# Gate and value of a second feed-forward layer by 15 block products in place of 18

**Trace summary.** One profiled execution on the slowest core, in us unless ns is written; L12 is line 12 of the kernel. 1 busy time (PEld: TensorE's weight loads), 2 busy tenths in 40 slices (PEclk: granted clock), 3 DMA queues, 4 the chain that ended last, 5 costly groups with the idle time before them and its releaser, 6 DMA issues.

```text
span 1041.3 us, 22682 instructions
## 1 busy us (share of the span) xinstructions
PE 1004.4 (96%) x9540; PEld 842.7 (81%) x9540; DVE 485.7 (47%) x686; ACT 315.9 (30%) x628; POOL 463.0 (44%) x367
## 2 busy tenths in 40 slices
PE   4798999999999999999999999999999999999997
PEld 3787997888888888888888888888888888888886
DVE  7799886445535644644137425225234234144110
ACT  2353433223233322332343521322312322312212
POOL 7789886655655755654143322122222122222221
PEclk9999998999999999999999999999999999999999
DMA  6553542123422323230042300100100100100000
GB/s 244 194 177 114 153 138 85 69 70 106 128 71 69 100 72 104 81 118 4 28 172 91 107 1 1 61 1 1 61 1 1 60 1 1 61 1 1 31 1 31
DMA packets 24132, 73.08 MB, mean 70 GB/s; under 512 B 4769, under 2 KB 7777, under 8 KB 24033
## 3 DMA queue, kind: packets, MB, share of 16 engines
q1 hardware_dynamic: 24032, 71.64, 20.5%
HBM read 61.10 MB, written 9.44 MB: 68 GB/s over the span
## 4 chain that ended last, share of the span: by engine, by line
PE 89%; issue 1%; DVE 1%; ACT 0%; POOL 0%; ACTq 0%; DVEq 0%
PE ps_gate L434 9%; PE ps_val L434 9%; PE ps_gate L435 9%; PE ps_gate L436 9%; PE ps_down L434 9%; PE ps_val L436 9%; PE ps_val L435 9%; PE ps_down L435 9%; PE ps_down L436 9%; PE ps_level L502 4%; PE ps_val L549 1%; PE ps_val L566 1%; PE ps_level L518 1%; PE ps_level L592 0%; DVE ps_val L848 0%
## 5 line engine op out<-in xcount | busy, mean ns | idle before, releaser
L1023 POOL TENSOR_TENSOR h_lo<-h_raw,h_hi 128x512 fp32r<-128x512 f32 (+1 forms) x156 | 207.8, 1332 | 479.0 <-ACT h_hi L650 479.0
L786 DVE TENSOR_TENSOR h_raw<-h_raw,ps_val 128x512 f32<-128x512 f32 (+1 forms) x156 | 100.6, 645 | 472.9 <-PE ps_val L436 472.8
L434 PE MATMUL ps_gate<-x_hi,gate_hi 128*128 128x512 f32 (+1 forms) x468 | 180.9, 386 | 1.7 <-DVE x_lo L806 1.2
L650 ACT ACTIVATE h_hi<-h_raw 128x512 fp32r<-128x512 f32 (+1 forms) x156 | 93.5, 600 | 286.8 <-DVE h_raw L786 286.6
L434 PE MATMUL ps_val<-x_hi,val_hi 128*128 128x512 f32 (+1 forms) x468 | 177.7, 380 | 2.0 <-DVE h_raw L786 2.0
L434 PE MATMUL ps_down<-h_hi,down_hi 128*128 128x512 f32 (+1 forms) x468 | 175.1, 374 | 2.2 <-POOL h_lo L1023 1.9
L436 PE MATMUL ps_gate<-x_lo,gate_hi 128*128 128x512 f32 (+1 forms) x468 | 175.5, 375 | 0.0
L435 PE MATMUL ps_gate<-x_hi,gate_lo 128*128 128x512 f32 (+1 forms) x468 | 175.4, 375 | 0.0
L436 PE MATMUL ps_val<-x_lo,val_hi 128*128 128x512 f32 (+1 forms) x468 | 175.2, 374 | 0.0
L435 PE MATMUL ps_val<-x_hi,val_lo 128*128 128x512 f32 (+1 forms) x468 | 175.2, 374 | 0.0
L435 PE MATMUL ps_down<-h_hi,down_lo 128*128 128x512 f32 (+1 forms) x468 | 174.6, 373 | 0.0
(11 more groups left out here) (103 smaller groups left out, 1088.4 us busy)
## 6 DMA issues: line engine op xcount, KB each, us to landing
r_block<-in_r_blk_dram SPq DMA_DIRECT2D x24, 768.0 KB, 4.9
staging<-in_weights_dram SPq DMA_DIRECT2D x36, 384.0 KB, 3.6
chunk_in<-in_a_t_dram SPq DMA_DIRECT2D x24, 512.0 KB, 3.7
chunk_in<-in_a_n_dram SPq DMA_DIRECT2D x24, 384.0 KB, 4.3
chunk_in<-x_dram SPq DMA_DIRECT2D x6, 768.0 KB, 5.6
out_dram<-x_out SPq DMA_DIRECT2D x6, 768.0 KB, 4.1
x_dram<-x_out SPq DMA_DIRECT2D x5, 768.0 KB, 6.9
x_raw<-y_last SPq DMA_DIRECT2D x132, 8.0 KB, 2.1
```

The lines of the kernel that those rows point to most:

```text
L434: nc.tensor.matmul(dst, w_hi, x_h, start=first, stop=False)
L650: nc.scalar.activation(h_hi[:, f % 3, 0:WIDTH[t]], h_raw[:, f % 2, 0:WIDTH[t]], ACT.Copy).then_inc(h_hi_done, 1)
L786: nc.vector.tensor_tensor(h_raw[:, f % 2, 0:WIDTH[t]], h_raw[:, f % 2, 0:WIDTH[t]], ps_val[:, 0, 0:WIDTH[t]], ALU.mult)\
L1023: nc.gpsimd.tensor_tensor(h_lo[:, f % 3, 0:WIDTH[t]], h_raw[:, f % 2, 0:WIDTH[t]], h_hi[:, f % 3, 0:WIDTH[t]].bitcast(F32), ALU.subtract). ...
```

**Starting point.**

- median of 3 runs: 1042.68 us (1040.7 to 1043.13)
- the profiled execution: 1043.42 us, its span 1041.3 us
- TensorE busy: 1004.4 us (96%), granted clock 0.994
- VectorE, ScalarE, GpSimd busy: 485.7, 315.9, 463.0 us
- chain of work that ended last: TensorE 89%
- copies of the output of a tile start: 516.5 us (layer 1's last but one tile) to 1037.0 us (layer 2's last copy)

**Task.**

```python
def _moe2_ref(x, w_gate, w_val, w_out, rms_g):       # x 3072x384, w_gate and w_val 384x1536, w_out 1536x384
    rms = np.sqrt(np.mean(x * x, axis=-1, keepdims=True) + 1e-06)
    xn = x / rms * rms_g
    g = xn @ w_gate
    silu = g * (1.0 / (1.0 + np.exp(-g)))
    val = xn @ w_val
    return (silu * val @ w_out).astype(np.float32)
```

**Patch.** Two tiles of 512 tokens now form a round, and three blocks of hidden columns a triple: 3 rounds of 4 triples. A triple's gate for both token tiles is a 3x3 by 3x2 product of blocks (128x128 weights, 128x512 tokens), which takes 18 block products directly; the change uses a bilinear scheme of 15 products of sums of weight blocks with sums of token blocks, whose results are added and subtracted into 6 outputs. The same holds for the value; a step is one product of the gate or of the value, three matmuls. The products run along two chains that each go on accumulating in one PSUM bank (one for the gate, one for the value); after each product the running sum is copied out by ScalarE (10 copies in a triple) or added to or subtracted from an output in SBUF by VectorE (24 in a triple), and the chain's next product waits for that. Down matmuls of earlier triples are placed between the steps, the rest after each round.

The 15 weight sums of each triple are made during layer 1 by VectorE and ScalarE, split, stored to DRAM (24 groups of 5 sums, high and low, 640 KB each) and loaded in every round through a ring of 7 groups. The token sums of a round are made by GpSimd, ScalarE and VectorE at the end of the round before. GpSimd also takes the Newton steps of the norm for rounds 2 and 3.

The core of the diff; waits and helpers are shortened.

```diff
+PRODUCT = (11, 4, 13, 5, 12, 6, 10, 1, 14, 0, 8, 3, 2, 7, 9)
+NPROD = len(PRODUCT)
+STEPS = 2 * NPROD
+LEFT = {0: ((1, 0, 0),), 1: ((1, 0, 1),), 2: ((1, 1, 1),), 3: ((1, 1, 0), (-1, 0, 0), (-1, 1, 1)), 4: ((1, 1, 2),),
+        5: ((1, 0, 0), (1, 1, 2)), 6: ((1, 0, 2), (-1, 0, 1), (-1, 1, 2)), 7: ((1, 2, 0),), 8: ((1, 2, 0), (-1, 1, 1)),
...
+ALONE = {6: (2, 1), 14: (1, 0), 3: (0, 1), 9: (0, 0)}
+MADE = PRODUCT
+SUMMED = (11, 4, 13, 5, 12, 10, 1, 0, 8, 2, 7)
...
+CHAINS = ((11, 13, 12, 10, 14, 8, 2, 7, 9), (4, 5, 6, 1, 0, 3))
+COPIED_TO = {11: 4, 4: 2, 13: 5, 5: 3, 12: 0}
+COPIES = 2 * len(COPIED_TO)
+ADDED_TO = {6: ((0, "add"), (5, "turn")), 10: ((4, "add"),), 1: ((3, "off"), (5, "off")), 14: ((2, "off"),), 8: ((3, "off"),),
+            3: ((3, "add"),), 2: ((3, "add"), (5, "add")), 7: ((4, "turn"),), 9: ((2, "add"),)}
+ADDS = 2 * sum(len(x) for x in ADDED_TO.values())
+ONLY = 0
+COMPLETE = {0: 6, 1: ONLY, 3: 2, 5: 2, 4: 7, 2: 9}
+SILU_AT = {0: 12, 1: 18, 3: 25, 5: 26, 4: 29, 2: 31}
+TIMES_AT = {1: 19, 0: 30, 3: 31, 4: 33, 5: 35, 2: 37}
...
+DOWN2 = [(0, q, m) for q in range(TRIPLES - 1) for m in (0, 2, 1)]
+BETWEEN = [(1, q, m) for q in range(2) for m in range(3)] + [(0, TRIPLES - 1, m) for m in (0, 2, 1)] + [(1, 2, m) for m in range(3)]
+BEHIND = [(1, TRIPLES - 1, m) for m in range(3)]
+DOWN2 = DOWN2 + BETWEEN + BEHIND
+DOWN_AT = (11, 13, 15, 15, 17, 25, 25, 27, 27)
+SPLIT_AT = (2, 6, 9)
+EARLY_SPLIT = (20, 27)
...
+NORM_STEP = ((1, 5), (2, 14))
+NORM_X = ((2, 0), (3, 6))
...
+            def load_ring(g):
...
+                sp.dma_start(ring[:, g % RING, :, :, :].rearrange("p x j f -> p x (j f)").bitcast(F32),
+                             sums_dram[g % GROUPS].rearrange("x p n -> p x n")).then_inc(ring_loaded[g % RING], 16)
...
+            def step(r, q, s):
+                i, value = s // 2, s % 2
+                p = PRODUCT[i]
+                chain = CHAINS[chain_of(p)]
+                g = r * GROUPS + q * 6 + i // FIVE * 2 + value
+                if i % FIVE == 0:
+                    pe.wait_ge(ring_loaded[g % RING], 16 * (g // RING + 1))
+                if q == 0 and value == 0:
+                    pe.wait_ge(x_hi_made, made(r, p))
+                    pe.wait_ge(x_lo_made, made(r, p))
+                if p == chain[0]:
...
+                    before = chain[chain.index(p) - 1]
+                    at = 2 * PRODUCT.index(before) + value
+                    if before in COPIED_TO:
+                        pe.wait_ge(part_copied, copies(r, q, at))
+                    elif before == ONLY and value:
+                        pe.wait_ge(times_done, finished(r, q, 1))
+                    elif before == ONLY:
+                        pe.wait_ge(silu2_done, silus(r, q, 1))
+                    else:
+                        pe.wait_ge(part_added, adds(r, q, at))
+                place = chain_bank(r, q, s)
+                hi, lo = ring[:, g % RING, 0, i % FIVE, :], ring[:, g % RING, 1, i % FIVE, :]
+                x_h, x_l = sum_of(p, x_sum_hi, x_sum_hi3), sum_of(p, x_sum_lo, x_sum_lo3)
+                nc.tensor.matmul(place, hi, x_h, start=p == chain[0], stop=False, skip_group_check=True)
+                nc.tensor.matmul(place, lo, x_h, start=False, stop=False, skip_group_check=True)
+                nc.tensor.matmul(place, hi, x_l, start=False, stop=True, skip_group_check=True).then_inc(step_done, 1)
...
+            for r in range(ROUNDS):
+                for q in range(TRIPLES):
+                    for s in range(STEPS):
+                        step(r, q, s)
+                        for i, at in enumerate(DOWN_AT):
+                            if at == s and q:
+                                down2_part(r, *DOWN2[3 * (q - 1) + i // KT], i % KT)
+                            elif at == s and r:
+                                down2_part(r - 1, *BEHIND[i // KT], i % KT)
+                        if r + 1 < ROUNDS and (q, s) in NORM_STEP:
+                            norm(2 * r + 2 + q - 1, bank[BANKS[r][q][4]])
+                for n, q, m in BETWEEN + (BEHIND if r + 1 == ROUNDS else []):
+                    for part in range(KT):
+                        down2_part(r, n, q, m, part)
...
+            def copy_part(r, q, s):
+                out = COPIED_TO[PRODUCT[s // 2]]
+                m, n = out // 2, out % 2
+                act.wait_ge(step_done, steps(r, q, s))
...
+                nc.scalar.activation(place, chain_bank(r, q, s), ACT.Copy).then_inc(part_copied, 1)
...
+            def sum_weights(u, more):
+                pc, third = u // 3, u % 3
+                dve.wait_ge(raw2_loaded, 16 * (pc + 1))
+                reach(dve, sums_stored[u % 2], 32 * (u // 2))
+                for j in range(FIVE):
+                    terms = LEFT[PRODUCT[third * FIVE + j]]
+                    place = sum_whole[:, u % 2, j, :]
...
+                    elif len(terms) > more:
+                        sign, m, k = terms[more]
+                        sofar = raw2[:, terms[0][1], terms[0][2], :] if more == 1 else place
+                        if more == 2:
+                            dve.wait_ge(sum_step, first_sum(u, j) + 1)
+                        nc.vector.tensor_tensor(place, sofar, raw2[:, m, k, :], ALU.add if sign > 0 else ALU.subtract)\
+                          .then_inc(sum_step, 1)
...
+            def add_part(r, q, s):
+                p = PRODUCT[s // 2]
+                for place, (out, how) in enumerate(ADDED_TO.get(p, ())):
+                    sofar = val_room(r, q, out) if s % 2 else h_of(r, q, out)
+                    dve.wait_ge(step_done, steps(r, q, s))
+                    if add_before(r, q, s, place):
+                        dve.wait_ge(part_added, add_before(r, q, s, place))
+                    else:
+                        dve.wait_ge(part_copied, copies(r, q, copy_step(out, s % 2)))
+                    new = chain_bank(r, q, s)
+                    one, two = (new, sofar) if how == "turn" else (sofar, new)
+                    nc.vector.tensor_tensor(sofar, one, two, ALU.add if how == "add" else ALU.subtract).then_inc(part_added, 1)
+            def times(r, q, out):
+                dve.wait_ge(silu2_done, silus(r, q, out))
...
+                nc.vector.tensor_tensor(h_of(r, q, out), h_of(r, q, out), value, ALU.mult).then_inc(times_done, 1)
...
+            for r in range(ROUNDS):
+                for q in range(TRIPLES):
+                    for s in range(STEPS):
+                        add_part(r, q, s)
+                        for out in OUTPUTS:
+                            if TIMES_AT[out] == s:
+                                times(r, q, out)
+                            elif TIMES_AT[out] == s + STEPS and q:
+                                times(r, q - 1, out)
+                        for n in range(2):
+                            if r + 1 < ROUNDS and NORM_STEP[n] == (q, s - 1):
+                                norm(2 * r + 2 + n)
+                            if r + 1 < ROUNDS and NORM_X[n] == (q, s):
+                                norm_x(2 * r + 2 + n)
...
+            def newton_step(k, i, part):
+                a, b, half = norm_of(k)
+                n = 12 * (k - 2) + 4 * i + 2 * part
+                if part == 0:
+                    pool.wait_ge(norm_step, 3 * k + 3)
+                    reach(pool, newton, n)
+                    nc.gpsimd.tensor_tensor(b, a, a, ALU.mult).then_inc(newton, 1)
+                    pool.wait_ge(newton, n + 1)
+                    nc.gpsimd.tensor_tensor(b, b, half, ALU.mult).then_inc(newton, 1)
...
+            for r in range(ROUNDS):
+                for q in range(TRIPLES):
+                    for i in range(3):
+                        if q:
+                            split_h2(r, *DOWN2[3 * (q - 1) + i])
+                        elif r:
+                            split_h2(r - 1, *BEHIND[i])
+                        for n in range(2):
+                            if r + 1 < ROUNDS and SQUARE_STEP[n][0][0] == q and n and i:
+                                add_squares(2 * r + 2 + n, i)
+                        if q == TRIPLES - 1 and r + 1 < ROUNDS and i == 1:
+                            for p in SUMMED[:SUMS_BEFORE[0]]:
+                                sum_x(r + 1, p)
+                    if r + 1 < ROUNDS and SQUARE_STEP[0][0][0] == q:
+                        add_squares(2 * r + 2, 1)
+                        add_squares(2 * r + 2, 2)
+                    for n in range(2):
+                        if r + 1 < ROUNDS and NORM_STEP[n][0] == q:
+                            for i in range(3):
+                                newton_step(2 * r + 2 + n, i, 0)
+                                newton_step(2 * r + 2 + n, i, 1)
...
```

More of the change, by code:

```diff
@@ L68 @@
 HIGH_SLOT = [PIECE_SLOT[j] - 3 for j in range(NPIECE)]
[L70 to L74, removed]
+LAST = TILES1 - 1
+DOWN2_HIGH = [ORDER.index(("down", 2 * p + 1)) for p in range(PAIRS)]
+DOWN2_LOW = [min(slot + 1, SLOTS - 1) for slot in DOWN2_HIGH]
@@ new lines @@
```

(180 more changed lines are left out.)

606 lines of the change are left out of this document (474 added, 132 removed), and 2 rows, old and new, of the table LEFT.

**Predicted.** TensorE alone was taken to set layer 2's time. From 1042.7 us, 49 us for 216 fewer matmuls came off and about 26 us of added costs came back, giving about 1019 us, range 1003 to 1038 us.

**Effect.** New time over old: 0.971, so faster.

The changed kernel takes 1011.45 us (1009.94 to 1012.64, 4 runs) against 1041.69 us for the kernel before: a ratio of 0.971, with a 95% interval from 0.969 to 0.974. That is 30.2 us less, where 23 us had been forecast; the 216 matmuls that fall away are worth 49.0 us at 0.227 us each.

A forecast was written before the change was run, and what follows sets the result against it.

The forecast's parts named there:

- The gain by the count: Layer 2's gate and value: 1296 matmuls become 1080, so 216 at 0.227 us fall away, 49 us on the path.
- The cost: Whole kernel: stalls and delays brought by the scheme give back about 26 us of the 49 us.
- VectorE falling behind in each triple: Layer 2: VectorE falls behind where products have two additions, about 0.8 us a triple, 10 us in all.
- The price of an addition: Layer 2, VectorE: 24 additions and 6 products a triple at about 0.687 us each make 20.6 us.
- GpSimd's Newton steps holding up two rounds: Norm: 12 operations at 1.475 us, 18 us, delay h's low parts and VectorE: 4 us per round, 8 in all.
- the 1.09 us of a scaling: VectorE's scalings of x, priced at 1.09 us, through which GpSimd's Newton operations hold up VectorE.
- The first triple without down matmuls: Layer 2's first triple has no down matmuls to hide behind, costing 3 us.
- Round starts and the norm at the end of layer 1: Round starts and the norm at layer 1's end together cost 5 us.
- The stream of weight sums hidden by the ring: Layer 2 loads: 640 KB groups used up in about 4.4 us; 768 KB landed in 5.6 us; seven in the ring hide that.
- The small delays allowed for in layer 1: Layer 1: making the weight sums adds small delays, with no separate size given.
- The way to a slower kernel: Layer 2: taking sums sets the rhythm, 5.5 us exposed per triple, 66 us back, 1060 us; slower by over 0.3%: chance 0.10.

**Why the prediction was right, and which terms were off.**

**The gain by the count was right, and it is the main cause.** The forecast priced 216 matmuls fewer at 0.227 us each, 49 us. Leaving out 216 matmuls in the kernel before, with no scheme at all, took it from 1041.16 to 993.08 us, 48.1 us, and its layer 2 from 444.4 to 395.5 us; putting 216 back into the changed kernel took it from 1011.45 to 1056.04 us. Layer 2 is set by the number of TensorE's matmuls before and after, and the changed kernel is faster because it has 1080 in place of 1296 for gate and value.

**The cost was forecast at 26 us and was 18.4 us**, the distance of the changed kernel from the one with nothing but 216 matmuls fewer. That is why the kernel came out at 1011 and not at 1019 us. Two of its terms were too high and one was too low. Most were allowances that were not worked out from rows, so that these errors partly cancel is luck. A late start means below what the distance of two matmul starts exceeds the usual 0.227 us by. The terms, one by one:

- *VectorE falling behind in each triple, 0.8 us a triple and 10 us in all: too high.* With the additions cut to a quarter of the columns the kernel took 1004.22 us, so three quarters of their columns cost 7.2 us, and most of that lies in the first triple, in two fourth triples and at the round ends, which the forecast had counted elsewhere. In the third round, with no norm beside it, the four triples have late starts of some 1.5 us together, apart from the round's end, where the forecast has 3.2 us; and 0.8 us of the 1.5 wait for a copy of ScalarE. The price of an addition was too high as well: the mean duration of a record, 0.687 us, was taken, but additions that follow each other and wait for nothing start 0.60 us apart. VectorE's timeline in the changed kernel:

```profile
684.15 0.67 DVE L1563 TENSOR_TENSOR room_b<-room_b,ps_val 128x512 f32<-128x512 f32 x1
684.75 0.68 DVE L1563 TENSOR_TENSOR h_second<-ps_val,h_second 128x512 f32<-128x512 f32 x1
685.35 0.67 DVE L1563 TENSOR_TENSOR room_b<-room_b,ps_level 128x512 f32<-128x512 f32 x1
685.95 0.68 DVE L1563 TENSOR_TENSOR room_d<-ps_level,room_d 128x512 f32<-128x512 f32 x1
```

  Twenty-four of them are 14.4 us and not 16.5 us. The 20 steps over which they spread take TensorE 13.6 us alone and about 20 us with the down matmuls between them, so by this estimate VectorE falls behind only where the down matmuls are missing.

- *GpSimd's Newton steps holding up two rounds, through the low parts of h and VectorE's scalings of x, 8 us: too high, and the way it came about was another.* With the steps on a quarter of the columns layer 2 got 2.4 us shorter. No matmul of layer 2 waited for a low part of h. In the fourth triple of two rounds VectorE came late to its additions, and TensorE waited; but VectorE had no idle time there, so it was not held by steps of the norm still to come. Its instructions with two inputs in SBUF took longer while GpSimd ran. VectorE and then GpSimd ahead of the late start at 685 us:

```profile
674.85 0.89 DVE L1573 TENSOR_TENSOR room_a<-room_a,room_c 128x512 f32<-128x512 f32 x1
675.66 1.53 DVE L1573 TENSOR_TENSOR h_second<-h_second,room_d 128x512 f32<-128x512 f32 x1
677.11 1.78 DVE L1573 TENSOR_TENSOR room_a<-room_a,room_b 128x512 f32<-128x512 f32 x1
678.82 1.78 DVE L1573 TENSOR_TENSOR h_second<-h_second,room_b 128x512 f32<-128x512 f32 x1
```
```profile
675.27 1.37 POOL L1786 TENSOR_TENSOR norm_room<-one_half,norm_room 128x512 f32<-128x512 f32 x1
676.72 1.63 POOL L1788 TENSOR_TENSOR norm_room<-norm_room 128x512 f32<-128x512 f32 x1
678.31 1.74 POOL L1731 TENSOR_TENSOR h_lo<-room_a,h_hi 128x512 fp32r<-128x512 f32 x1
```

  With the Newton steps on a quarter of the columns they end at 668.4 us, GpSimd is idle until 677.36 us, and the same products of VectorE take 0.69 us each:

```profile
675.01 0.69 DVE L1573 TENSOR_TENSOR h_second<-h_second,room_d 128x512 f32<-128x512 f32 x1
675.61 0.69 DVE L1573 TENSOR_TENSOR room_a<-room_a,room_b 128x512 f32<-128x512 f32 x1
676.21 0.69 DVE L1573 TENSOR_TENSOR h_second<-h_second,room_b 128x512 f32<-128x512 f32 x1
```

  The forecast had both prices as means that hide this. It took a product at 0.687 us from the kernel before, where one input is in PSUM; in the changed kernel 60 of the 72 products have both in SBUF and take 0.91 us on average, 0.68 to 1.78 us. And the 1.09 us of a scaling was, in the kernel before, the mean of eight at 0.75 us and four at 1.78 us. The Newton steps themselves were priced at 1.475 us, the time of a subtraction that makes a low part, and took less. GpSimd's groups by form in the changed kernel:

```profile
L1788 POOL TENSOR_TENSOR norm_room<-norm_room 128x512 f32<-128x512 f32 x12 | 16.2, 1350 | 0.9
L1783 POOL TENSOR_TENSOR norm_room<-norm_room,half_mean 128x512 f32<-128x512 f32 x12 | 15.5, 1295 | 0.9
...
L1786 POOL TENSOR_TENSOR norm_room<-one_half,norm_room 128x512 f32<-128x512 f32 x12 | 13.2, 1096 | 0.9
...
L1781 POOL TENSOR_TENSOR norm_room<-norm_room 128x512 f32<-128x512 f32 x12 | 12.5, 1041 | 10.7 <-DVE norm_room L1490 9.6
```

  A tile's 12 steps are three times these four, 14.3 us and not 18 us.

- *The first triple without down matmuls, 3 us: right.* From 597 to 620 us the late starts sum to 3.3 us, and with the additions on a quarter of the columns 0.8 us were left.

- *Round starts and the norm at the end of layer 1, 5 us: too low.* Layer 1's last tile alone became 5.9 us longer, and the three round ends cost 1.0 us each. In the last tile VectorE now works off the norm of two tiles of tokens between the products of layer 1, in one list. Its timeline there:

```profile
557.45 0.69 DVE L1499 TENSOR_TENSOR norm_room<-norm_room 128x512 f32<-128x512 f32 x1
558.18 0.69 DVE L1501 TENSOR_TENSOR norm_room<-norm_room 128x512 f32<-128x512 f32 x1
558.79 0.68 DVE L1342 TENSOR_TENSOR h_raw<-h_raw,ps_val 128x512 f32<-128x512 f32 x1
```

  The product at 558.79 us comes behind norm steps, ends at 559.47 us, and TensorE starts at 559.52 us, after 1.3 us of idle time. With the Newton steps on a quarter of the columns the tile took 77.6 us in place of 81.0 us. Another 1.6 us at the tile's beginning come from ScalarE, whose squares of the tokens stand ahead of a SiLU and wait for their load; in the chain of work that ended last the DMA into x_raw runs from 516.12 us for 5.67 us. ScalarE's timeline there:

```profile
521.81 1.15 ACT L1174 ACTIVATE norm_room<-x_raw 128x512 f32<-128x512 f32 x2 [2.27 <-DMA x_raw<-x_dram]
522.86 0.58 ACT L1073 ACTIVATE h_raw<-ps_gate 128x512 f32<-128x512 f32 x1
```

  TensorE's next matmul started at 523.49 us, released by that SiLU. That wait was not tried by itself. The norm's matmuls for one more tile of tokens add 0.6 us.

- *The stream of weight sums hidden by the ring: right.* No late start in layer 2 is ended by a DMA. A group of 640 KB landed in 4.8 us, about the 4.4 us in which one is used up, with seven in the ring. The small delays allowed for in layer 1 did not show.

**The way to a slower kernel**, that the taking of sums sets the rhythm, did not come about: with more matmuls the time rose by nearly all that they cost, which it could not have done behind VectorE.

**Where the 18.4 us went.** Against the kernel before with 216 matmuls fewer, layer 1's last tile is 5.9 us longer: 3.4 us went with shorter Newton steps, 1.6 us belong to the late load and 0.6 us to the norm's further matmuls. Layer 2 is 13.1 us longer, and its late starts are 15.6 us against 3.1 us, so they are nearly all of it. Three quarters of the additions' columns are worth 7.9 us there; the 2.4 us of the Newton steps lie largely within them, since both runs lose the same late starts. What stays open is about 5 us: with the additions narrow, some 2 us of late starts are left at the round ends and 1.4 us at two starts that wait for a copy of ScalarE, and no run tried those.

**What to carry to other kernels.**

Where TensorE is busy throughout at full clock, a scheme with fewer products pays its count times the distance between starts, less the late starts that it brings; both can be read from a trace before and after. The room for the added work is on the other engines, but each of them works its list in order: put a long chain of small steps where the engine has nothing that TensorE waits for, and give each partial sum several products of slack, as the four steps between two products of a chain do here. Price a stream of elementwise instructions by the distance between their starts, not by their durations; and before a mean duration is carried over, look whether it is a mean of two levels (here 0.75 and 1.78 us) and what another engine did during the longer ones.

**What the hardware showed that was not expected.**

VectorE's subtractions of two tensors in SBUF took 0.68 us or 1.77 us in layer 2, and which one depended on GpSimd, while its additions with one input in PSUM stayed at 0.67 to 0.69 us in all 288 records. GpSimd's and then VectorE's timeline at the start of the second round:

```profile
714.22 1.41 POOL L1731 TENSOR_TENSOR h_lo<-h_raw,h_hi 128x512 fp32r<-128x512 f32 x1 [0.29 <-ACT h_hi L1233]
...
718.30 1.33 POOL L1731 TENSOR_TENSOR h_lo<-h_second,h_hi 128x512 fp32r<-128x512 f32 x1 [0.37 <-ACT h_hi L1233]
```
```profile
714.41 1.77 DVE L1549 TENSOR_TENSOR x_sum_lo<-x_second,x_sum_hi 128x512 fp32r<-128x512 f32 x1
...
718.41 1.77 DVE L1549 TENSOR_TENSOR x_sum_lo<-x_raw,x_sum_hi 128x512 fp32r<-128x512 f32 x1
...
722.41 0.68 DVE L1549 TENSOR_TENSOR x_sum_lo<-x_second,x_sum_hi 128x512 fp32r<-128x512 f32 x1
```

The two long ones began 0.1 to 0.2 us after a GpSimd subtraction and ended 0.55 us after its end (714.22 + 1.41 = 715.63 us; 714.41 + 1.77 = 716.18 us); the short one ran while GpSimd was idle. So it is throughout layer 2: of VectorE's 102 products, scalings and subtractions with two inputs in SBUF, 34 began while a GpSimd instruction was running that they outlasted, and all 34 ended 0.55 us after it; the 62 that began with GpSimd idle took at most 0.75 us. The other six took 0.68 us, and the GpSimd instruction beside them ended after them. The Trainium skill says in "SBUF — State Buffer", section "Who interferes with whom", that a VectorE instruction with two SBUF inputs contends with a GpSimd instruction that reads SBUF, that the ports they share are an exclusive lock, and that the order of issue decides which of the two blocks. These rows agree; the 0.55 us would then be what was left to do. The additions that TensorE waits for here have an input in PSUM and kept their own duration, while GpSimd was busy for 200 of layer 2's 407 us. They were late all the same where products and scalings ahead of them in VectorE's list were lengthened, as in the fourth triples.
